# Attention with two halves of 288 queries in the product with v, and another way to turn the output back

## The edit

The halves of the product with v are 288 queries each and no longer overlap: before, they were 320 wide, and the 64 queries of the last chunk were computed in both. The last chunk is copied to `pT` as two pieces of 32 queries, one at the end of each half. Turning back takes four matmuls per head and not five: two of 144 columns, each of which serves one 128-query chunk of both halves at once (the identity blocks of both halves side by side), and two with 32 query rows each for the last chunk. Rows 64 to 127 of the last chunk's place in `o_ps` are set to zero once at the start.

```diff
-    HQ = 2 * P + REM
+    HQ = S // 2
+    RH = REM // 2
-    AT = (0, P, HQ, HQ + P, 2 * P)
+    AT = (0, P, HQ, HQ + P)
-    pT = [ar2(f"pT{i}", [P, CH * S + REM], F32) for i in range(2)]
+    pT = [ar2(f"pT{i}", [P, CH * S], F32) for i in range(2)]
...
                         ins = nc.tensor.matmul(o_ps[h * D:(h + 1) * D, 0:HQ], v1[n % 2][0:rows, kc, :],
-                                               turned_p(n)[0:rows, kc, 2 * P * h:2 * P * h + HQ],
+                                               turned_p(n)[0:rows, kc, HQ * h:HQ * h + HQ],
                                                start=kc == 0, stop=kc == FULL)
...
                 pe.wait_ge(s_oe, n + 1)
-                for c, (at, h) in enumerate(((0, 0), (P, 0), (REM, 1), (REM + P, 1), (0, 1))):
-                    ins = nc.tensor.matmul(o_ps[:, c * OW:(c + 1) * OW], oT[n % 2][:, at:at + P],
+                both = o_ps[:, 0:FULL * OW].rearrange("p (h m w) -> p m h w", h=2, w=OW)
+                for m in range(2):
+                    nc.tensor.matmul(both[:, m, :, :], oT[n % 2][:, m * P:(m + 1) * P], IE[:, n % H, :, :],
+                                     start=True, stop=True)
+                for h in range(2):
+                    ins = nc.tensor.matmul(o_ps[h * RH:(h + 1) * RH, FULL * OW:CH * OW], oT[n % 2][:, 2 * P:HQ],
                                            IE[:, n % H, h, :], start=True, stop=True)
                 ins.then_inc(s_tr, 1)
...
-                w, m, o = (P, FULL, P) if c < FULL else (REM, CH, LASTQ)
-                nc.scalar.activation(turned_p(n)[:, 0:m, AT[c]:AT[c] + w],
-                                     t_ps[:, 0:m * o].rearrange("p (k q) -> p k q", q=o)[:, :, 0:w],
-                                     ACT.Copy).then_inc(s_te, 1)
+                if c < FULL:
+                    dst = turned_p(n)[:, 0:FULL, AT[c]:AT[c] + P]
+                    src = t_ps[:, :].rearrange("p (k q) -> p k q", q=P)
+                else:
+                    dst = pT[n % 2][:, :].rearrange("p (k h q) -> p k h q", h=2, q=HQ)[:, :, :, 2 * P:HQ]
+                    src = t_ps[:, 0:CH * LASTQ].rearrange("p (k q) -> p k q", q=LASTQ)[:, :, 0:REM].rearrange(
+                        "p k (h q) -> p k h q", h=2)
+                nc.scalar.activation(dst, src, ACT.Copy).then_inc(s_te, 1)
...
+            nc.vector.memset(o_ps[D:P, FULL * OW:CH * OW], 0.0)
```

More of the change, by code:

```diff
@@ L175, in turned_p @@
     def turned_p(n):
-        return pT[n % 2][:, 0:CH * S].rearrange("p (k q) -> p k q", q=S)
+        return pT[n % 2][:, :].rearrange("p (k q) -> p k q", q=S)
     def unit(q):
@@ L467, in turned_rest @@
                 at = FULL * S
-                dst = pT[n % 2][0:LASTK, at:at + 2 * HQ].rearrange("p (h q) -> p h q", q=HQ)[:, :, 0:2 * P]
+                dst = pT[n % 2][0:LASTK, at:at + S].rearrange("p (h q) -> p h q", q=HQ)[:, :, 0:2 * P]
                 nc.scalar.activation(dst, o_ps[0:LASTK, :].rearrange("p (h q) -> p h q", h=2),
```

## The program it belongs to

```python
# q, k, v: (4, 8, 576, 64) f32: 4 batches of 8 heads, 576 positions, width 64
scores = q @ k.T / 8
attn   = softmax over the keys, entries below (row maximum - tau) dropped
out    = attn @ v                       # per head: 576 x 64
x      = out.transpose(0, 2, 1, 3).reshape(2304, 512)
# then a mixture of 8 experts (512 -> 1024 -> 512, one expert per row of x, chosen by
# x_normed @ expert_emb_normed.T), then a dense layer (512 -> 2048 -> softplus -> 512)
```

## Where the time went without the edit

| what | us |
|---|---|
| median of three executions | 1176.11 |
| span of the profiled execution, first to last instruction | 1174.4 |
| TensorE busy | 1099.0 (94%) |
| VectorE busy | 636.4 (54%) |
| ScalarE busy | 560.4 (48%) |
| GpSimd busy | 522.3 (44%) |
| mean granted TensorE clock, share of full | 0.973 |

### Its profile

The page is one execution under the profiler, slowest core; times in us unless marked ns, Lnnn a source line. Parts: engine busy times, 40 slices in busy tenths (PEclk is TensorE's granted clock), DMA queues, the critical chain, the costliest instruction groups (busy, mean ns, idle before and its releaser), DMA issues. The chain is left out here.

```text
span 1174.4 us, 18334 instructions
## 1 busy us (share of the span) xinstructions
PE 1099.0 (94%) x5875; PEld 867.0 (74%) x5876; DVE 636.4 (54%) x1222; ACT 560.4 (48%) x997; POOL 522.3 (44%) x496
## 2 busy tenths in 40 slices
PE   4989999889999689999999999799999999999997
PEld 3766677666776468888888887578788788788896
DVE  5876988887887222212212221565655555565654
ACT  4775678677777122222222221654445444444444
POOL 7555566676563253754476445123123222213121
PEclk8998999999999789999999999899999999999999
DMA  3465223234221365778767785100010000000000
GB/s 106 139 206 190 70 80 99 56 106 135 70 70 34 130 248 209 233 278 301 250 238 280 256 297 189 45 9 28 1 45 19 9 36 27 9 36 19 1 37 19
DMA packets 59937, 135.34 MB, mean 115 GB/s; under 512 B 24280, under 2 KB 28120, under 8 KB 57056
## 3 DMA queue, kind: packets, MB, share of 16 engines
q0 software_dynamic: 14496, 84.94, 20.7%
q1 hardware_dynamic: 45376, 49.58, 14.1%
HBM read 76.83 MB, written 19.92 MB: 82 GB/s over the span
## 5 line engine op out<-in xcount | busy, mean ns | idle before, releaser
L1364 POOL TENSOR_TENSOR gl<-rc,gh 128x512 fp32r<-128x512 f32 (+1 forms) x80 | 92.9, 1183 | 300.4 <-ACT gh L1492 300.4
L984 POOL TENSOR_TENSOR ring<-raw,ring 128x1024 f32 (+1 forms) x64 | 151.1, 2393 | 46.2 <-DMA ring<-raw 46.1
L560 DVE TENSOR_REDUCE nmx<-sc_ps 128x1 f32<-128x576 f32 x160 | 120.4, 752 | 54.9 <-PE sc_ps L326 53.8
L446 ACT ACTIVATE ering<-sc_ps,nmx 128x576 f32<-128x576 f32 x160 | 118.0, 738 | 31.0 <-DVE nmx L560 30.5
L325 PE MATMUL sc_ps<-khl,qhh 128*128 128x288 f32 x320 | 109.7, 357 | 21.8 <-POOL khl L771 12.2
L1542 DVE TENSOR_SCALAR rc<-c_h 128x512 f32<-128x512 f32 (+1 forms) x80 | 51.0, 638 | 137.3 <-ACT ea L1479 135.8
L1395 PE MATMUL c_h<-c_xT,ring 128*128 128x512 f32 (+2 forms) x320 | 120.7, 377 | 3.1 <-DVE c_xT L1516 3.1
L457 ACT ACTIVATE pT<-t_ps 128x512 f32<-128x512 f32 (+1 forms) x160 | 90.2, 564 | 67.8 <-PE t_ps L343 56.3
L1396 PE MATMUL c_h<-c_xT,ring 128*128 128x512 f32 (+2 forms) x320 | 120.9, 378 | 0.0
L1397 PE MATMUL c_h<-c_xT,ring 128*128 128x512 f32 (+2 forms) x320 | 119.6, 374 | 0.0
L375 PE MATMUL o_ps<-pT,v 128*64 128x320 f32 (+1 forms) x640 | 109.6, 457 | 9.4 <-DMA v<-in_v_dram 8.6
(11 more groups left out here) (199 smaller groups left out, 2378.5 us busy)
## 6 DMA issues: line engine op xcount, KB each, us to landing
ring<-raw POOLq DMA_DIRECT2D x16, 2048.0 KB, 10.8
raw<-in_moe_w_dram POOLq DMA_DIRECT2D x14, 2048.0 KB, 9.7
q_in<-in_q_dram SPq DMA_DIRECT2D x64, 144.0 KB, 2.8
k_in<-in_k_dram SPq DMA_DIRECT2D x64, 144.0 KB
xs<-rows_in SPq DMA_DIRECT2D x25, 256.0 KB, 3.9
slots_out<-ys SPq DMA_DIRECT2D x25, 256.0 KB, 4.5
v<-in_v_dram SPq DMA_DIRECT2D x32, 128.0 KB
first<-in_moe_w_dram SPq DMA_DIRECT2D x2, 2048.0 KB, 11.2
```

What stands on the lines that cost most here:

```text
L446: nc.scalar.activation(flat(ering[g % 2]), halves(sc_ps[g % NS]), ACT.Exp, bias=nmx[:, g % 4:g % 4 + 1]).then_inc(s_e, 1)
L560: nc.vector.reduce_max(nmx[:, at:at + 1], halves(sc_ps[g % NS]), AX_XY, negate=True).then_inc(s_max, 1)
L984: ins = nc.gpsimd.tensor_tensor(ring[:, bass.ds(side, 1), 2 * u + 1, w].rearrange("p o w -> p (o w)"), raw[u][:, w], ring[:, bass.ds(side, ...
```

## On the chip

New time over old: 0.9926, so faster.

The changed kernel takes 1169.82 us (median of 14 runs, 1166.46 to 1173.42), the kernel before 1177.5 us (median of 14, 1172.76 to 1184.26). The ratio is 0.9926, 95% interval 0.9905 to 0.9947: 8.7 us faster, between 6.2 and 11.2. The profiled run, at 1173.42 us (span 1171.6 us), is the slowest of the 14; its mean granted TensorE clock is 0.966, the median of the 14 runs is 0.9705, that of 23 runs of the kernel before, made on another occasion, 0.972.

A forecast was written before the change was run, and what follows sets the result against it. TensorE was taken to pace the attention (busy 57.84 of 60 us). Savings of 0.27 and 0.35 us, together 0.6 us a head, made 20 us over 32 heads; waits for VectorE left 12 us, giving 1164 us, range 1155 to 1173.

The forecast's parts named there:

- The product with v a tenth shorter: Attention, product with v: a tenth fewer columns saves 0.27 us of about 2.7 us a head on TensorE.
- Turning the output back 0.35 us a head shorter: Attention, turning back: four wide and four narrow instructions take 0.75 us a head instead of 1.10, 0.35 less.
- A third to a half of the saving lost to waits for VectorE: Attention: part of the 20 us gain becomes TensorE waits for VectorE's masked probabilities, leaving 12 us.
- TensorE's clock as the way to a slower kernel: Attention: new waits lower TensorE's granted clock; 5% of 360 us loses 18 us, ending at 1182 us; chance of slower 0.05.
- What comes after the attention moves forward by as much: After the last head: ranking, scattering of rows and experts start earlier by as much as the attention shortens.

## Review

### Why the prediction was right, and which terms were off

The forecast was 1164 us in a range of 1155 to 1173, a gain of 12 us; measured were 1169.82 us and a gain of 8.7 us (6.2 to 11.2). The direction, the range and the main mechanism held: TensorE sets the pace of the attention, its time a head falls, and a part of the saving is lost to waits that begin at VectorE. One term of the sum was too large, and the reason given for the loss was not the one that the runs show.

- **The product with v a tenth shorter, 0.27 us a head.** Held: 0.25 us by the rows of the timeline, and 0.25 us in the pace of heads that nothing disturbs (9.92 us a head with 320 columns, 9.67 with 288). The whole product took 3.15 us a head (1.23 + 1.23 + 0.69) and not the 2.7 that the forecast took a tenth of; what got shorter is the step from one pair of halves to the next, 0.26 us before and 0.24 after within a run of them, and a head has ten pairs.
- **Turning the output back 0.35 us a head shorter.** This is the term that was mis-sized: it measured 0.19 us on the timeline and about 0.15 us in the pace of heads. The forecast put the wide products at 0.13 us an instruction and the narrow ones at 0.06, and both prices were about right: wide ones follow each other at 0.12 us once under way, and the four narrow ones took 0.25 us. It left out two longer steps: 0.21 us from the first wide instruction to the second, and 0.22 us from the last wide one to the first narrow one. The wide ones thus fill 0.66 us and not 0.52. Twice the columns cost little more time an instruction (0.11 us apart at 72 columns, 0.12 at 144), which is why fewer and wider products pay at all: with the wide products split in two, and the rest of the change kept, turning back took 1.28 us, more than the 1.10 us of the kernel before, and the kernel was only 1.9 us faster than it (between 4.0 faster and 0.2 slower).
- **A third to a half of the saving lost to waits for VectorE.** The saving was 14 us and not 20, and 8.7 arrived: four tenths lost. The main cause of the outcome is that TensorE's path is 0.44 us a head shorter, and that stalls of one instruction of VectorE take a part of it back. The forecast laid the loss to VectorE's load of 87% and its order of work, and expected waits for the masked probabilities; the share came out right by luck. In the profiles these waits rose from 8.2 to 11.4 us, and those for ScalarE's copies by more, from 3.1 to 7.4. The runs showed a narrower cause for both: the tiny instruction that makes the limits (row maximum less tau, 128x2) takes 0.23 us when left alone and up to 3.29 us while GpSimd computes, 0.60 us on the mean. Four heads in a row with limits of up to 1.48 us take the same time before and after (41.55 and 41.74 us), and a head whose limits are at most 0.43 us gains 0.40 us. With the limits made by an instruction that is never held up (0.156 to 0.158 us in all 80 cases), the kernel before fell from 1177.9 to 1156.4 us and the changed one from 1169.8 to 1144.6. The waits for VectorE are gone then, and those for ScalarE's copies down to 1.6 us, though VectorE is still busy for 85% of the time between 280 and 340 us, so that load alone does not make them; and the change is worth 11.8 us. Of the 5.3 us that were missing, about 3 were thus lost to the stalls, give or take as much again for noise.
- **TensorE's clock as the way to a slower kernel.** The forecast feared that new waits would lower the clock and cost 18 us. The chain is real but small. In the profiled run of the changed kernel a wait of 2 us for the stalled limits was followed by about 6.8 us at 1.2 GHz, the lower of the two levels, where the kernel before had 3.4 us. By the medians of the runs the mean granted clock went from 0.972 to 0.9705, which on 1170 us is about 1.7 us of full-clock time, not 18.
- **What comes after the attention moves forward by as much.** This held where the stalls are gone: between the two kernels with the other limits, the last matmuls of the attention (the last ranking) start 12.6 us earlier and the span is 13.5 us shorter. In the profiles of the kernel before and of the changed one it is 4.5 us and 2.8 us; the latter is of the slowest of the 14 runs.

Of the 14 us, 2 us are missing even without the stalls. The even pace of heads shows 0.40 us and not 0.44 a head, 12.8 us; the last microsecond was not settled. It may lie in waits for v's load, which fall in three to five heads of each profile and differ from run to run.

That GpSimd holds the limits up is shown by the times of both (all 70 that took over 0.3 us overlap a GpSimd instruction, and none of the 60 that overlap none took more than 0.29 us) and by the instruction that took their place; no run took GpSimd's work away.

The Trainium skill, "SBUF — State Buffer", section "Who interferes with whom", says that VectorE and GpSimd share a pair of ports as an exclusive lock, that `tensor_scalar` can enter the modes that take it, and that `tensor_reduce` on trn2 never contends. The runs agree: the `tensor_scalar` of two columns took from 0.228 to 3.29 us, the reduction in its place 0.156 to 0.158. The ports themselves no run shows.

### What to carry to other kernels

When TensorE sets the pace and another engine is close behind, look for the instruction of that engine whose longest case is many times its shortest, even if it handles two columns; here a saving of 0.40 us a head on TensorE showed in a head where that instruction was hardly held up, and not in four where it was. Take such a stall away first: here that was worth 21 us by itself, more than the 8.7 us of the change, which was then worth 11.8 us. When small products are merged into wider ones, take the time from start to start out of the trace, and count the longer steps as well, at the first product and from a wide weight tile to a narrow one: here they took 0.18 us a head more than the steady price of 0.12 us an instruction, half of the 0.35 us that was forecast.

### What the runs showed of the hardware that was not expected

A VectorE instruction on 128x2 elements in SBUF took 14 times its shortest time (3.29 against 0.228 us) while GpSimd computed, and a reduction of 128x4 to 128x2 in its place never took more than 0.158 us. Instructions of one fp32 product with 128 weight columns started 0.11 us apart at 72 moving columns and 0.12 us at 144. The first product with 32 weight columns started 0.2 us after the last wide one, with 72 columns as with 144, and four such narrow instructions took 0.25 us.
